# Attention half a batch ahead, and the two-part casts of squares and mixes moved to ScalarE and VectorE

## The diff under test

The list `ORDER` becomes `FRONT + BACK`, each half a batch of the first network and half the attention. The stage before the loop is `START` (chunks 0 to 2 of batch 0 and its mixes 0 to 5) and then `FRONT`. A pass of the loop is `BACK` and then `FRONT`: `BACK` has the second half of batch b - 1's network beside chunks 0 to 2 of batch b, `FRONT` the first half of batch b's network beside chunks 3 to 5 of the same batch. `LAST` is `BACK` without attention. The step `("S", n)` stores a result.

High parts of squares and of mixes are cast on ScalarE, at the next tile's step (`square_high`, `mix_high`), and all low parts are subtractions on VectorE (`square_low`, `mix_low`). GpSimd keeps `queries` and the low parts of the first network's weights. The landing buffers of a chunk, `raw` and `vraw`, are three instead of two. The weights land in other places, in three groups (w_r, w_k, w_v) with a semaphore each, and are split at the steps that `WEIGHT_STEPS` names. The load of `w_in` no longer waits on SyncE for the last R tile (VectorE does, in `second`).

```diff
-ORDER = ([("R", t) for t in range(6)]
-         + [("A1", 0), ("K", 0), ("K", 1), ("A2", 0), ("K", 2), ("K", 3), ("A1", 1), ("K", 4), ("K", 5),
-            ("A2", 1), ("K", 6), ("A1", 2), ("K", 7), ("A2", 2), ("V", 0), ("X", 0), ("X", 1), ("A1", 3),
...
+FRONT = [("R", 0), ("A1", 3), ("R", 1), ("R", 2), ("A2", 3), ("K", 0), ("K", 1), ("A1", 4),
+         ("K", 2), ("K", 3), ("A2", 4), ("K", 4), ("K", 5), ("A1", 5), ("K", 6), ("K", 7), ("A2", 5), ("V", 0),
+         ("X", 6), ("X", 7), ("V", 1), ("X", 8), ("X", 9), ("V", 2), ("X", 10), ("X", 11), ("S", 2)]
+BACK = [("R", 3), ("R", 4), ("R", 5), ("K", 8), ("A1", 0), ("K", 9), ("K", 10), ("A2", 0), ("K", 11), ("A1", 1),
+        ("K", 12), ("K", 13), ("A2", 1), ("K", 14), ("A1", 2), ("K", 15), ("V", 3), ("A2", 2), ("X", 0), ("V", 4),
+        ("X", 1), ("X", 2), ("X", 3), ("V", 5), ("X", 4), ("X", 5), ("S", 5)]
+START = [(kind, c) for c in range(NC // 2) for kind in ("A1", "A2")] + [("X", m) for m in range(6)]
...
+WEIGHT_STEPS = {("A2", 0): (0, 1, 2), ("A2", 1): (3, 4, 5), ("R", 0): (6, 7), ("R", 1): (8, 9), ("R", 2): (10, 11),
+                ("K", 0): (12, 13)}
...
-SECOND_STEPS = {4: 0, 7: 1, 9: 2, 12: 3}
+SECOND_STEPS = {9: 0, 10: 1, 12: 2, 13: 3}
...
                     for c in range(NC):
-                        if c < 2:
+                        if c < 3:
                             sp.wait_ge(gaps, c + 1)
                         load(0, c)
                         if c == 1:
-                            weights()
+                            sp.dma_start(mus[:, :, :], mu).then_inc(mu_in, 16)
+                            weights(wr)
+                        if c == 2:
+                            weights(wk)
+                            weights(wv)
...
-                sp.wait_ge(tile_done, NT * B + 6)
                 sp.wait_ge(mix_done, NX * (B + 1))
...
+                def mix_high(b, m):
+                    half, r, g = m // 6, m // GD % 2, m % GD
+                    hold(act, mix_done, b, NX, NX + m + 1)
+                    hold(act, tile_done, b, NT, users(m))
+                    nc.scalar.activation(xm[r][0][:, g, half * TW:(half + 1) * TW], mix[m % NMIX][:, :],
+                                         ACT.Copy).then_inc(mix_hi, 1)
+                def square_high(moe, n):
+                    hold(act, sq_done, moe, 16, n + 1)
+                    hold(act, tile_done, moe, NT, 0 if n < 8 else PLACE["V", 2] + 1)
+                    nc.scalar.activation(sqs[0][:, n % GF, :], sq[n % 2][:, :], ACT.Copy).then_inc(sq_hi, 1)
...
                     hold(dve, sq_lo, moe, 16, n - 1)
                     nc.vector.tensor_tensor(sq[n % 2][:, :], relu[n % 4][:, :], relu[n % 4][:, :],
                                             ALU.mult).then_inc(sq_done, 1)
-                    nc.vector.tensor_copy(sqs[0][:, n % GF, :], sq[n % 2][:, :]).then_inc(sq_hi, 1)
+                def square_low(moe, n):
+                    hold(dve, sq_hi, moe, 16, n + 1)
+                    nc.vector.tensor_tensor(sqs[1][:, n % GF, :], sq[n % 2][:, :],
+                                            sqs[0][:, n % GF, :].bitcast(f32), ALU.subtract).then_inc(sq_lo, 1)
```

More of the change, by code:

```diff
@@ L92, in split_products, with later, batch @@
         return nc.tensor.matmul(out_ap, w_lo, x_hi, start=False, stop=last)
+    def later(b):
+        return b + 1 if isinstance(b, int) else (b, 1)
+    def batch(b, kind, n):
+        half = n // GF if kind == "K" else n // GD
+        return B if b is None else b if half else later(b)
     def row(t):
@@ L188, in network @@
             first.close()
+            landing = ExitStack()
+            sb = opener(landing)
+            sb("under_landing", [P, at_sqs], mybir.dt.uint8)
+            sq_landing = sb("sq_landing", [P, 2 * GF * TW])
+            sb("rs_landing", [P, 6 * TW])
+            k_landing = [sb(f"k_landing{i}", [P, GD, S]) for i in range(2)]
+            landing.close()
             used[0] = 0
@@ L346, in _ @@
                 else:
-                    weights()
+                    sp.dma_start(mus[:, :, :], mu).then_inc(mu_in, 16)
+                    for parts in (wr, wk, wv):
+                        weights(parts)
                     attended(0)
@@ L619, in _ @@
                     act.wait_ge(bounds_done, 1)
-                run(0, None)
+                run(0, START + FRONT)
                 with act.Fori(1, B) as b:
-                    run(b, b)
-                run(None, B)
+                    run(b, BACK + FRONT)
+                run(None, LAST)
                 for s in stored:
@@ L803, in run @@
                         keys(b, 0)
-                    for kind, n in FIRST_ORDER if moe is None else LAST if b is None else ORDER:
+                    for kind, n in steps:
+                        moe = batch(b, kind, n)
                         if kind == "H":
                             step(n)
-                        if moe is None and (kind, n) == ("A2", 0):
+                        if first and (kind, n) == ("A2", 0):
                             dve.wait_ge(mu_in, 16)
@@ L969, in add_to_outs, with run @@
                         last.then_inc(o_step, 1)
-                def run(b, moe):
-                    for kind, n in FIRST_ORDER if moe is None else LAST if b is None else ORDER:
-                        if b is not None and attends and kind == "A1":
+                def run(b, steps):
+                    first = isinstance(b, int)
+                    for kind, n in steps:
+                        moe = batch(b, kind, n)
+                        if attends and kind == "A1":
                             scores(b, n)
-                        if b is not None and attends and kind == "A2":
+                        if attends and kind == "A2":
                             outputs(b, n)
-                        if moe is not None and kind in "RKV":
+                        if first and kind in "RKV" and (kind, n) in WEIGHTS_FOR:
+                            pe.wait_ge(w_lo_done, WEIGHTS_FOR[kind, n])
+                        if kind in "RKV":
                             tile(moe, kind, n)
@@ L980, in run @@
                             hidden(n)
-                run(0, None)
-                pe.wait_ge(w_lo_done, len(LAND))
+                run(0, START + FRONT)
                 with pe.Fori(1, B) as b:
-                    run(b, b)
-                run(None, B)
+                    run(b, BACK + FRONT)
+                run(None, LAST)
                 for i in range(HEAD, NH - 1):
```

212 lines of the change are left out of this document (106 added, 106 removed), and 3 rows, old and new, of the table ORDER.

## What the kernel has to compute

```python
# 1. gated linear attention, per head
state = alpha[:, :, t, :, None] * state + k[:, :, t] (outer) v[:, :, t]
y[:, :, t] = q[:, :, t] @ state
# 2. first feed-forward network (x_prev is x shifted by one position)
xk = mu_k * x + (1.0 - mu_k) * x_prev
xr = mu_r * x + (1.0 - mu_r) * x_prev
x  = sigmoid(xr @ w_r) * (np.maximum(xk @ w_k, 0.0) ** 2 @ w_v)
# 3. second network: relu, a convolution over 3 positions, a gate
h = np.maximum(x @ w_in, 0.0)
conv_out = conv_w[0] * h[s - 1] + conv_w[1] * h[s] + conv_w[2] * h[s + 1]
out = (h * sigmoid(conv_out)) @ w_out
```

## Baseline

| | |
|---|---|
| runs | 660.78 us median (659.35 to 661.62) |
| profiled execution | 660.29 us, its span 658.7 us |
| TensorE (PE) busy | 582.7 us, 88% |
| VectorE (DVE) busy | 491.8 us, 75% |
| ScalarE (ACT) busy | 313.7 us, 48% |
| GpSimd (POOL) busy | 192.7 us, 29% |
| granted TensorE clock, mean | 0.96 of full speed |
| L452, low parts of squares on POOL | 64 instructions, 74.5 us |
| L742, high parts of squares on DVE | 64 instructions, 48.4 us |
| L738, squares on DVE | 64 instructions, 49.4 us |
| L485, outputs copied to `xT` on ACT, nine a chunk | 216 instructions, 58.1 us, 269 ns each |

### One profiled run, no edit

One profiled execution on the slowest core, in us unless ns is written; L12 is line 12 of the kernel. 1 busy time (PEld: TensorE's weight loads), 2 busy tenths in 40 slices (PEclk: granted clock), 3 DMA queues, 4 the chain that ended last, 5 costly groups with the idle time before them and its releaser, 6 DMA issues.

```text
span 658.7 us, 10955 instructions
## 1 busy us (share of the span) xinstructions
PE 582.7 (88%) x3690; PEld 565.6 (86%) x3690; DVE 491.8 (75%) x676; ACT 313.7 (48%) x680; POOL 192.7 (29%) x203
## 2 busy tenths in 40 slices
PE   1576689897999898999998998989999999999994
PEld 1466589797998897998898997979999999999993
DVE  6589989989669889669889545675767766767662
ACT  1556736442356342356342330334656656656551
POOL 3376535345235345234355222330000000000000
PEclk9888989999999899999899998989999999999997
DMA  7934323532124422124300140320101101002002
GB/s 133 273 70 77 60 37 67 91 61 49 54 45 82 71 60 48 60 48 79 65 24 0 49 168 13 108 97 25 54 20 72 38 37 73 0 1 73 1 0 76
DMA packets 44729, 40.43 MB, mean 61 GB/s; under 512 B 2833, under 2 KB 42513, under 8 KB 44689
## 3 DMA queue, kind: packets, MB, share of 16 engines
q1 hardware_dynamic: 41232, 35.22, 23.6%
q10 hardware_dynamic: 3456, 4.72, 1.9%
HBM read 30.49 MB, written 9.44 MB: 61 GB/s over the span
## 4 chain that ended last, share of the span: by engine, by line
PE 31%; DVE 29%; issue 16%; ACT 11%; POOL 2%; DVEq 1%; DMA 0%; POOLq 0%; ACTq 0%
PE ps_mm L90 7%; PE ps_mm L91 7%; PE ps_mm L92 7%; DVE cv L773 5%; DVE gate L781 5%; DVE cv L776 4%; ACT cv L544 4%; DVE sq L738 4%; ACT gate L550 4%; PE ps_y L903 2%; ACT h L536 2%; DVE after L680 2%; POOL sqs L452 2%; PE ps_y L905 2%; PE ps_y L904 2%
## 5 line engine op out<-in xcount | busy, mean ns | idle before, releaser
L485 ACT ACTIVATE xT<-ps_y 32x128 f32<-32x128 f32 (+2 forms) x216 | 58.1, 269 | 95.5 <-PE ps_y L905 93.3
L452 POOL TENSOR_TENSOR sqs<-sq,sqs 128x384 fp32r<-128x384 f32 x64 | 74.5, 1165 | 70.3 <-DVE sqs L742 46.5
L90 PE MATMUL ps_mm<-sqs,wv 128*128 128x384 f32 x192 | 67.5, 352 | 6.2 <-POOL sqs L452 6.2
L90 PE MATMUL ps_mm<-xm_k,wk 128*128 128x384 f32 x192 | 66.6, 347 | 0.0
L91 PE MATMUL ps_mm<-sqs,wv 128*128 128x384 f32 x192 | 65.6, 342 | 0.0
L92 PE MATMUL ps_mm<-sqs,wv 128*128 128x384 f32 x192 | 65.5, 341 | 0.0
L92 PE MATMUL ps_mm<-xm_k,wk 128*128 128x384 f32 x192 | 64.5, 336 | 0.0
L91 PE MATMUL ps_mm<-xm_k,wk 128*128 128x384 f32 x192 | 64.5, 336 | 0.0
L738 DVE TENSOR_TENSOR sq<-relu 128x384 f32<-128x384 f32 x64 | 49.4, 772 | 14.5 <-ACT relu L603 14.2
L903 PE MATMUL ps_y<-qd,state 112*96 112x128 f32 x160 | 37.3, 320 | 25.9 <-DVE probs L696 18.4
L603 ACT ACTIVATE relu<-ps_mm 128x384 f32<-128x384 f32 x64 | 31.2, 490 | 58.6 <-PE ps_mm L92 54.4
(11 more groups left out here) (141 smaller groups left out, 1706.5 us busy)
## 6 DMA issues: line engine op xcount, KB each, us to landing
raw<-in_qka SPq DMA_DIRECT2D x48, 288.0 KB, 5.4
vraw<-in_v SPq DMA_DIRECT2D x24, 192.0 KB, 2.4
x_scratch<-rs ACTq DMA_DIRECT2D x24, 192.0 KB, 1.8
x<-x_scratch SPq DMA_DIRECT2D x12, 384.0 KB, 4.1
out_y<-ys SPq DMA_DIRECT2D x24, 192.0 KB, 2.0
stage<-in_w_in SPq DMA_DIRECT2D x3, 512.0 KB, 4.2
stage<-in_w_out SPq DMA_DIRECT2D x8, 192.0 KB, 3.3
rs<-in_w_k SPq DMA_DIRECT2D x2, 512.0 KB, 8.9
```

The source lines that it names most:

```text
L90: nc.tensor.matmul(out_ap, w_hi, x_hi, start=first, stop=False)
L452: nc.gpsimd.tensor_tensor(sqs[1][:, n % GF, :], sq[n % 2][:, :], sqs[0][:, n % GF, :].bitcast(f32), ALU.subtract).then_inc(sq_lo, 1)
L485: last = nc.scalar.activation(xT[q0:q0 + rows, g, 1 + c * CH:1 + (c + 1) * CH], ps_y[r0:r0 + rows, p * CH:(p + 1) * CH], ACT.Copy)
```

## On the chip

The edit saved 2.4% of the run time.

The changed kernel takes 644.67 us, the median of 4 runs (644.07 to 645.22), beside 661.04 us for the kernel before (4 runs, 659.35 to 661.62): a ratio of 0.976 (0.974 to 0.978). It is 16 us faster. I had said 651.5, in a range of 638 to 664.

What follows compares the result with a forecast made beforehand. The loop was taken as close to TensorE's bound (busy 92.2 of 98.2 us). 99.9 + 3 x 98.0 + 48.7 = 442.6 us for the point at 451.6, 9.0 less, so 651.5 us; range 638 to 664.

Steps and rivals of the forecast that it cites:

- the 646 to 658 of the forecast itself: Whole kernel: the time if the forecast holds and none of the three rivals does; chance 0.44.
- A pass: 98.0 forecast: Loop: `BACK` 53.5 us plus `FRONT` 44.5 us make 98.0, against 98.2 before; ends 92.1 and 101.9.
- The two waits: TensorE in `BACK`: 2.2 us at chunk 0's scores and 6.0 in V3 for low parts 14 and 15.
- the sum of VectorE's chain, 29.7 us: VectorE in `BACK`, from 9.8 to low part 15 at 39.5: maskings, `keys`, squares, low parts, state steps and blocks.
- The loop gains nothing: Loop: two waits of 2.3 and 2.5 us are replaced by one of 2.2 and one of 6.0.
- The block, 1.4 us: VectorE behind each `keys`: waiting for GpSimd's three `queries` instructions costs 1.4 us a chunk; ends nothing and 2.4.
- The start: 53.4 forecast: Before the loop: a chain through ScalarE lets R0 of batch 0 start at 53.4 instead of 73.7; ends 48 and 58.
- `FRONT(0)`: 46.5 forecast: `FRONT` of batch 0: 44.5 us and 2 more for GpSimd's low parts of w_v holding VectorE, ending at 99.9.
- `LAST`: 48.7 forecast: Last stage: V3 ends at 32.9, 11 us late behind the second network's weights, then 15.8 to V5's end; ends 43 and 52.
- The first (VectorE hardly waits for `queries`): Loop: VectorE gets its turn after each GpSimd instruction, V3 waits 2 to 4 us; time about 640, chance 0.27.
- The second did not happen: Rival: VectorE becomes the loop's bound, its chain reaching V3's last two k; time about 663, slower, chance 0.17.
- The third did not happen: Rival: the ends give little back, R0 at 58 and `LAST` 52 us; time about 660, chance 0.12.

Runs made afterwards that it cites:

- casts_alone: Kernel before, with only the casts moved (high parts to ScalarE, low parts to VectorE), old order, buffers and start kept: 650.54 us, ratio 0.987.
- vpad_on_act: Changed kernel with both copies of the values into `vpad` moved from GpSimd to ScalarE: 638.80 us, ratio 0.973 to the kernel before.
- start_later_wk: Changed kernel; at the start chunk 2's scores are masked before `keys(3)` and w_k is cast behind chunk 2's `knat`: 645.22 us.
- wo_after: Changed kernel; in `LAST` ScalarE casts the last square's high part before the eight casts of the second network's output weights: 639.88 us.
- order_alone: Changed kernel with the casts put back where they were; only the new order, its buffers and the start remain: 678.30 us, ratio 1.029.

## Review

### Where the prediction held and where it missed

The forecast was a gain of 9 us and the measured one is 16: 644.7 lies inside the stated range, but below the 646 to 658 of the forecast itself, and two of its signs missed (a pass of 96.5 to 99.5, a wait of 5 to 7 us in V3). The errors have both signs: 2.0 us too little up to `FRONT(0)`'s end, 8.2 too much behind it.

- **A pass: 98.0 forecast, 95.9 measured.** The two waits stand where they were said to be, and for the reasons given; V3's was mis-sized, 3.6 for 6. The step that failed is the sum of VectorE's chain, 29.7 us: it is 28.1 (207.45 to 235.57). Squares and low parts are 0.51, not 0.60, since in a run of them the hand-over is an overlap: 15 x 0.09 = 1.35. The state steps are 1.50 each (215.38 to 216.88), not 1.77: 0.5. The blocks behind `keys` are 1.6, 1.6 and 1.25, against 1.4 each: 0.3 the other way. So low part 15 is there 37.8 us behind R3 and not 39.5; TensorE reaches the wait at 33.4 and not 33.0, and these two make up the 2.1 us by which 3.6 and 0.3 fall short of 6. `FRONT` took 44.1 for 44.5. "The loop gains nothing" was therefore wrong: it gains 2.3 us a pass over the windows of before, about as much as `casts_alone` does.
- **The block, 1.4 us.** It measured 1.25 to 1.6, and 0.9 to 1.0 in `vpad_on_act`, where GpSimd has one instruction there: `qd`'s multiplication makes the larger part and the two copies the other 0.7. The Trainium skill, page "SBUF — State Buffer", section "Who interferes with whom", says that the one that issues second blocks for the whole instruction of the first; the estimate made from it, a wait for one instruction, was 0.9. The trace agrees with it for one instruction of GpSimd, and three in a row cost more.
- **The start: 53.4 forecast, 53.7 measured**, and the chain through ScalarE holds as far as chunk 2's output (46.0 forecast, 46.4 measured). But I had GpSimd's low parts of w_k only beside `keys(3)`; in the change they and the `queries` behind them hold a state step for 4.7 us as well (43.63 to 48.34). That hides behind ScalarE's copies, and decides once ScalarE is faster, as `start_later_wk` shows.
- **`FRONT(0)`: 46.5 forecast, 48.2 measured.** I had priced the low parts of w_v at 2 us over 44.5; it is 4.1 over the 44.1 of a pass. With the vpad copies off GpSimd it took 46.5. How much of the 4.1 is blocks and how much clock (0.95 in that window) stays open.
- **`LAST`: 48.7 forecast, 46.9 measured.** w_out was issued 17.8 us after R3, not 19.8: a split of w_in takes 0.68 + 1.23, not 2.6, because the 1.92 us of the row of before were those of a subtraction beside GpSimd, which is now at rest. `wo_after` confirms the place and the mechanism of the last wait; the longer wait at the fifth k stays in it.
- **Rivals.** The first (VectorE hardly waits for `queries`) is refuted in its mechanism by the blocks of 1.25 to 1.6 us, although V3's wait is as short as it would have had it and the measured time lies between its 640 and the forecast's 651.5. The second did not happen, but a loop bound by a chain is what the order gives when the casts have not moved: in `order_alone` a pass takes up to 108 us, and V3 waits for GpSimd's low part. The third did not happen.
- **What stays open**: why the slow stretch comes behind one wait of 2.7 us and not behind another, and behind one of 1.7 us and not behind one of 1.96, and why R0 started between 51.7 and 53.7 in kernels with the same start.

### What to carry to other kernels

A new order and the placement of work on engines are not separate edits: this order cost 20 us with one placement and gave some 6 on top of the other. Add up the chain of the engine that feeds the last wait from its own start times, in a run of like instructions and not from single durations, and put work that does not depend on it ahead of that wait: here one swapped pair in a list gave as much as two thirds of the whole change. Before an engine is relieved, look at what stands in the same microseconds on an engine that can hold it up, as GpSimd does VectorE here.
